# An attention and mixture-of-experts kernel: the first expert's w1 split at another place, and the next tile's transposes at another place

**Trace summary.** The page is one execution under the profiler, slowest core; times in us unless marked ns, Lnnn a source line. Parts: engine busy times, 40 slices in busy tenths (PEclk is TensorE's granted clock), DMA queues, the critical chain, the costliest instruction groups (busy, mean ns, idle before and its releaser), DMA issues.

```text
span 735.6 us, 13594 instructions
## 1 busy us (share of the span) xinstructions
PE 700.2 (95%) x5103; PEld 639.5 (87%) x5103; DVE 383.7 (52%) x767; ACT 324.3 (44%) x703; POOL 141.0 (19%) x189
## 2 busy tenths in 40 slices
PE   5999999929899999989999999999999999999997
PEld 3888888819899999979899899899999999998896
DVE  5576667566678888656544333433333333333332
ACT  3767767625555555635343232333233233223232
POOL 8648866450222222100000000000000000000000
PEclk9999999968999999999999999999999999999999
DMA  9788886114946666810002000200200020001001
GB/s 156 145 185 176 194 173 133 55 40 155 382 145 212 210 219 214 267 60 1 1 1 86 1 1 1 86 1 1 63 24 1 1 86 1 1 1 43 1 1 43
DMA packets 106986, 65.57 MB, mean 89 GB/s; under 512 B 79938, under 2 KB 102756, under 8 KB 106928
## 3 DMA queue, kind: packets, MB, share of 16 engines
q1 hardware_dynamic: 102864, 60.18, 30.6%
q0 software_dynamic: 2816, 4.60, 2.0%
q10 hardware_dynamic: 1248, 0.02, 0.1%
HBM read 53.69 MB, written 12.80 MB: 90 GB/s over the span
## 4 chain that ended last, share of the span: by engine, by line
PE 90%; DVE 2%; DMA 2%; ACT 2%; issue 2%; POOL 1%; POOLq 0%; DVEq 0%; SPq 0%; ACTq 0%
PE bank_A L870 8%; PE bank_A L871 8%; PE bank_A L869 8%; PE bank_A L807 4%; PE bank_L L869 4%; PE bank_L L871 4%; PE bank_L L870 4%; PE bank_P L871 4%; PE bank_P L870 4%; PE bank_P L869 4%; PE bank_kT L870 3%; PE bank_kT L871 3%; PE bank_kT L869 3%; PE bank_YT L871 3%; PE bank_YT L870 3%; PE bank_YT L869 3%
## 5 line engine op out<-in xcount | busy, mean ns | idle before, releaser
L1250 DVE TENSOR_TENSOR g_lo<-g,g_hi 128x512 fp32r<-128x512 f32 x96 | 66.5, 692 | 67.0 <-ACT g_hi L695 67.0
L695 ACT ACTIVATE g_hi<-g 128x512 fp32r<-128x512 f32 x96 | 60.7, 632 | 73.1 <-DVE g L1248 73.1
L1248 DVE SCALAR_TENSOR_TENSOR g<-cut,bank_A 128x512 f32<-128x512 f32 x60 | 41.2, 687 | 92.8 <-ACT cut L692 92.8
L692 ACT ACTIVATE cut<-bank_A 128x512 f32<-128x512 f32 x60 | 35.9, 598 | 101.3 <-PE bank_A L871 100.8
L871 PE MATMUL bank_A<-mT_hi,wi_lo 128*128 128x512 f32 x180 | 71.0, 394 | 0.0
L870 PE MATMUL bank_A<-mT_lo,wi_hi 128*128 128x512 f32 x180 | 70.9, 394 | 0.0
L869 PE MATMUL bank_A<-mT_hi,wi_hi 128*128 128x512 f32 x180 | 70.0, 389 | 0.0
L590 ACT ACTIVATE bank_A<-ident,own 128x128 f32<-128x128 f32 x192 | 59.1, 359 | 5.5 <-DVE A_sb L1041 3.0
L1248 DVE SCALAR_TENSOR_TENSOR g<-cut,bank_kT 128x512 f32<-128x512 f32 x36 | 24.7, 687 | 66.6 <-ACT cut L692 66.6
L692 ACT ACTIVATE cut<-bank_kT 128x512 f32<-128x512 f32 x36 | 21.5, 598 | 69.7 <-PE bank_kT L871 69.7
L674 ACT ACTIVATE hT_hi<-bank_A 128x256 fp32r<-128x256 f32 x48 | 18.4, 384 | 56.9 <-PE bank_A L871 56.9
(11 more groups left out here) (240 smaller groups left out, 1848.3 us busy)
## 6 DMA issues: line engine op xcount, KB each, us to landing
raw<-in_moe_w_dram SPq DMA_DIRECT2D x24, 512.0 KB, 5.8
raw<-in_moe_w_dram SPq DMA_DIRECT2D x7, 1536.0 KB, 6.9
r_in<-in_r_dram SPq DMA_DIRECT2D x24, 192.0 KB, 4.4
k_in<-in_k_dram SPq DMA_DIRECT2D x24, 192.0 KB, 4.7
v_in<-in_v_dram SPq DMA_DIRECT2D x24, 192.0 KB, 3.4
x_scratch<-y_sb SPq DMA_DIRECT2D x24, 192.0 KB, 2.3
out_dram<-o_sb SPq DMA_DIRECT2D x12, 384.0 KB, 2.8
m_in<-x_scratch SPq DMA_DIRECT2D x5, 768.0 KB, 5.3
```

The costliest lines, as they stand in the source:

```text
L692: eng.activation(cut[f % 2][:, :], p_H[f % 3][:, :], ACT.Relu, bias=0.5, scale=1.0 / 6.0).then_inc(s_cut, 1)
L695: eng.activation(g_hi[f % 4][:, :], g[f % 2][:, :], ACT.Copy).then_inc(s_ghi, 1)
L1248: eng.scalar_tensor_tensor(g[f % 2][:, :], cut[f % 2][:, :], 1.0, p_H[f % 3][:, :], ALU.min, ALU.mult).then_inc(s_g, 1)
L1250: eng.tensor_tensor(g_lo[f % 4][:, :], g[f % 2][:, :], g_hi[f % 4][:, :].bitcast(F32), ALU.subtract).then_inc(s_glo, 1)
```

**Starting point.**

| what | value |
|---|---|
| median time of 3 runs | 743.3 us (743.0 to 743.84) |
| the profiled execution's own time | 737.41 us |
| span of its profile | 735.6 us |
| TensorE matmul busy | 700.2 us (95%) |
| VectorE busy | 383.7 us (52%) |
| ScalarE busy | 324.3 us (44%) |
| GpSimd busy | 141.0 us (19%) |
| share of TensorE in the chain that ended last | 90% |
| last step of the plan on VectorE starts | 156.11 us |
| TensorE's longest wait for gathered rows, before the first tile | 11.0 us |

**Reference program.**

```python
# 1: linear attention with a decaying state, 8 heads of 48
for t in range(S):
    cur = einsum('bhd,bhe->bhde', u * k_t, v_t)
    y[:, :, t] = einsum('bhd,bhde->bhe', r_t, state + cur)
    state = w * state + einsum('bhd,bhe->bhde', k_t, v_t)
# 2: tokens with x @ w_skip > 0 go to one of 8 experts
xc = x[do_compute]; e_idx = argmax(xc @ w_gate)
for e in range(E):
    h = maximum(xc[mask] @ w1[e], 0.0)      # 384 x 1024
    y[mask] = gate_w * (h @ w2[e])          # 1024 x 384
out[do_compute] = xc + y
# 3: a dense pair of layers on all tokens
h = x @ w_in                                # 384 x 2048
return (h * clip(h + 3, 0, 6) / 6) @ w_out
```

**Modification.** Two moves. The split of the first expert's w1 leaves `incoming(0)`: ScalarE does its part (three copies of 128x1024) right after its last exponentials of the attention, ahead of its wait for the plan; VectorE does its part (three subtractions of 128x1024) inside the plan, behind the step that writes `plan` and ahead of the one that computes `col_e`. For later tiles the split stays where it was. On TensorE the transposes of the next tile's rows (`rows_T`) move from before the second layer's first half to between its two halves.

```diff
--- before.py
+++ after.py
@@ -651,14 +651,20 @@
 
                 eng.activation(wo_hi[:, f, :], wo_raw[:, f, :], ACT.Copy).then_inc(s_wohi, 1)
 
-            n_tiles = tiles_planned(eng)
-
-            def incoming(j, m, i):
-
-                wait(eng, s_h, G1 * j)
+            def split_w1(j):
+
                 for kc in range(KC):
                     eng.wait_ge(s_raw1[kc], 16 * (j + 1))
                     eng.activation(w1_hi[:, kc, :], raw1[:, kc, :], ACT.Copy).then_inc(s_w1hi, 1)
+
+            split_w1(0)
+            n_tiles = tiles_planned(eng)
+
+            def incoming(j, m, i):
+
+                if not isinstance(j, int) or j:
+                    wait(eng, s_h, G1 * j)
+                    split_w1(j)
                 for t in range(TH):
                     eng.wait_ge(s_gT, TH * j + t + 1)
                     eng.activation(xgT_hi[:, :, t * P:(t + 1) * P], p_xgT[t][:, 0:D].rearrange("p (k t) -> p k t", k=KC),
@@ -898,9 +904,10 @@
                         a = three(p_h[f % 3][:, 0:TT], w1_hi[:, kc, piece], w1_lo[:, kc, piece],
                                   xgT_hi[:, kc, :], xgT_lo[:, kc, :], kc == 0, kc == KC - 1)
                     a.then_inc(s_h, 1)
-                with eng.If(n_tiles > j + 1):
-                    rows_T(j + 1, m + i, 1 - i)
                 for t in range(TH):
+                    if t == TH - 1:
+                        with eng.If(n_tiles > j + 1):
+                            rows_T(j + 1, m + i, 1 - i)
                     wait(eng, s_y2ev, TH * j + t + 1 - TH)
                     for f in range(G1):
                         if t == 0:
@@ -1166,6 +1173,12 @@
             route_slot(rts[NC], NC, last, half_B, p_countB)
             rt = steps_of(NC + 1)
 
+            def split_w1(j):
+
+                for kc in range(KC):
+                    eng.wait_ge(s_w1hi, KC * j + kc + 1)
+                    eng.tensor_tensor(w1_lo[:, kc, :], raw1[:, kc, :], w1_hi[:, kc, :].bitcast(F32), ALU.subtract).then_inc(s_w1lo, 1)
+
             shape3 = [P, MAXT, E]
             rt(eng.tensor_tensor(over[:, :, :], p_countB[:, B, :].unsqueeze(2).to_broadcast([P, E, NK]), limits[:, :, :], ALU.is_gt))
             rt(eng.tensor_reduce(tiles_e[:, :], over[:, :, :], AXX, ALU.add))
@@ -1198,9 +1213,8 @@
 
             def incoming(j, m, i):
 
-                for kc in range(KC):
-                    eng.wait_ge(s_w1hi, KC * j + kc + 1)
-                    eng.tensor_tensor(w1_lo[:, kc, :], raw1[:, kc, :], w1_hi[:, kc, :].bitcast(F32), ALU.subtract).then_inc(s_w1lo, 1)
+                if not isinstance(j, int) or j:
+                    split_w1(j)
                 for t in range(TH):
                     tok = slice(t * P, (t + 1) * P)
                     eng.wait_ge(s_gThi, TH * j + t + 1)
```

**Outcome.** The edit saved 0.95% of the run time.

| | kernel before | changed kernel |
|---|---|---|
| median time, same chip | 743.15 us (742.08 to 743.84, 4 runs) | 736.55 us (735.85 to 737.16, 4 runs) |
| ratio to before | | 0.9905, 95% interval 0.9886 to 0.9924 |
| the profiled execution's own time | 737.41 us | 736.82 us |
| span of its profile | 735.6 us | 735.0 us |
| TensorE matmul busy | 700.2 us (95%) | 698.5 us (95%) |

The account below looks back on a forecast made before the run. It took TensorE's work and two waits for gathered rows, before the first expert tile and inside the second, as the bound; 1.6 + 4.4 = 6.0 us gave 737.3 us, between 735.8 and 740.5.

Parts of the forecast that it names:

- the gain in the second tile: Second expert tile: transposes between the second layer's halves find their rows, next tile starts at 204.5 instead of 208.9: 4.4 us.
- two limits: Third tile's start: TensorE ends layer and transposes at 204.4; the operand is ready at 203.91 + 0.55 = 204.5.
- the first two gathers as held: Before the first tile: GpSimd gathers of 1.71 and 1.90 us should each take about 1.0, worth 1.6 us.
- harmless: Plan before the first tile: ends 3.5 us later, near 159.8, but its readers act on it later than that.
- strongest way to the other side: Later plan holds next tile's gather up to 3.5 us, TensorE waits before third tile, clock falls: 744.5 us; slower 0.03.
- some tenths: Other expert tiles: order kept, operand still held by the w1 subtractions; they may give some tenths of a us.
- the sum: Whole kernel: 1.6 us before the first tile plus 4.4 us in the second tile, 6.0 us.

**Why the prediction was right.**

It said 737.3 us, 6.0 us below the kernel before; 736.55 was measured, 6.6 below by the medians and 7.1 by the ratio. The main cause is the second expert tile. Before, TensorE stood 2.3 us and then 0.3 us at the transposes of the third tile's gathered rows, and the second layer behind them took 10.0 us at a mean granted clock of 0.83, where 8.3 us at 1.00 is the time of an undisturbed one. So that tile's step, from its first matmul to the next tile's, was 22.2 us; with the transposes between the halves of the second layer it is 17.9 us. That is 4.3 of the 7.1 us. With the transposes alone moved the kernel took 737.96 us beside 742.48 for the kernel before, 4.5 us less by the medians and 5.5 by the ratio.

- The forecast put the gain in the second tile at 4.4 us, by two limits: TensorE done with the layer, and VectorE done with the next tile's operand 0.1 us later. Measured 4.33 us, and the third tile did start with that operand. It was right in size and in what sets the end.
- Why the rows were late was not asked in the forecast and did not have to be. It was w_out, the second weight matrix of the dense stage: its eight loads, 3 MB, were all issued behind the second tile's weights. With those loads spread over the tiles and the transposes at their old place, the gathered rows landed in 3.7 us in place of 6.8 and the kernel took 738.11 us beside 742.81.
- The forecast read the first two gathers as held by VectorE's three subtractions (the first w1's split), 1.6 us in all. Measured: a start of the first tile 1.3 us earlier in one profile of the changed kernel and 1.9 us in the other. The reading was tested twice. With each subtraction cut in four at its old place the gathers took 1.09 and 1.01 us in place of 1.71 and 1.90; with the subtractions behind the plan as before and only ScalarE's part early, a gather that began 0.1 us into one of them took 2.02 us. So the gather waits for the end of the VectorE subtraction that runs, no longer. The Trainium skill, "SBUF — State Buffer", section "SBUF: two separate sides", says that VectorE and GpSimd share a port pair, which whichever starts first gets for the whole instruction; a VectorE operation with two inputs from SBUF takes it too, but only against a GpSimd operation that reads SBUF. By that rule the traces agree: these subtractions have two such inputs, the gather takes its row numbers from a tile in SBUF (`who`), and the hold ends with the instruction. In time the move of the split alone gave 0.6 us by the medians and 1.1 by the ratio, which is not clear of no change.
- The plan ends 3.5 us later, and the forecast called that harmless. Its strongest way to the other side was that this holds the next tile's gather and brings 744.5 us. The next tile's first gather started 9.9 us after the last slots (168.94 - 159.00), before it was 11.1 (163.60 - 152.48): not held at all.
- For the other tiles it allowed some tenths. They gave 0.57 us over the four steps from the fourth tile to the eighth. These steps are 17.62 or 17.64 us now and were 17.73 to 17.84, because the transposes had waited a little for rows there too: those of the second half of the rows started 0.39 to 0.50 us after those of the first, where it is 0.32 us without a wait.
- Not in the sum: the first tile's step became 1.0 us shorter. Without it the two profiles would lie 6.1 us apart, so the forecast does not owe its closeness to this. There the granted clock stood at 0.50 for the tile's first 5.4 us before and for 3.2 us after. With VectorE's first subtractions at their old place this step was 19.2 to 20.4 us in six profiles, with them early 19.1 to 19.9 in four (those whose transposes stood ahead of or between the halves, and without added matmuls); the ranges overlap, so how much of it belongs to the change stays open. The changed kernel itself had 19.11 us in one profile and 19.61 in the other. The Trainium skill, "TensorE: Matmul & The Clock Gate", section "What's actually happening", says that the number of matmuls at the low clock differs from run to run of one kernel; the changed kernel's two profiles agree with that. That the low clock itself is what costs was shown: in the changed kernel with w_out's loads spread this step was 19.86 us, and with TensorE kept busy up to the first tile besides, by matmuls whose result nobody reads, 17.70 us at a clock of 1.00.

What stays open: why the attention took 6.5 us less in the profiled execution of the kernel before than in the changed kernel's, and at least 5.9 us less than in any other profile. It is not the change: four kernels with VectorE's and ScalarE's first split at its old place have the last slots at 159.4 to 161.1 us as well. But it would have hidden the gain from anyone who compared the two spans (735.6 and 735.0 us) alone.

**What to carry to other kernels.**

Put work that needs a late transfer behind as much independent work of the same engine as its own followers leave room for. Between the halves of the second layer the transposes cost no wait; behind both halves TensorE stood 1.4 us in each tile for what follows them, and a step was 1.6 us longer. Look for what is ahead of the late transfer, too; loads that nobody needs soon are better spread than queued at once. Here moving w_out's eight loads as one block to the end only moved the wait (744.03 us beside 742.48), and spreading them over the tiles gave 738.11 us beside 742.81. When two profiles differ less, or more, than the medians, compare them from the last common event ahead of the change and not from the start of the span.

**What the runs showed of the hardware.**

- One VectorE subtraction of 128x1024 f32 from SBUF held a GpSimd gather up to its end: 1.71 to 2.02 us in place of 1.0. The same work in instructions of a quarter the length held it by at most 0.1 us (1.09 and 1.01), though it takes 4.20 us in place of 3.50.
- A gap of 2.34 us ahead of the dense stage was followed by a granted clock of 0.90 over its first 17 us in the profiles before and after, and by 1.00 in the one with only the transposes moved, where the stage took 415.6 us in place of 417.2. Three more kernels' profiles have 415.6, seven more have 417.0 to 417.6. Here are the windows after the change, and with only the transposes moved:

```profile
317.80:335.00 17.20, 17.15 (x72) 14.38 (x73) 11.07 (x20) 8.27 (x17) 0.00 (x0) 0.90 0.15 47
```

```profile
322.80:340.00 17.20, 17.19 (x79) 14.47 (x80) 12.05 (x22) 9.69 (x19) 0.00 (x0) 1.00 0.14 47
```

  So a gap of the same length cost 1.6 us in some profiles and nothing in others. No single edit divides the two groups: both have kernels with the transposes between the halves and kernels with the loads spread. Single profiles may therefore differ by that much; two of the same kernel with and without it were not taken.
- Gaps of 1.4 us in each tile, with the transposes behind both halves, brought no fall: the granted clock was 1.00 from 196 to 310 us, and the steps were alike to 0.03 us.
